# Weight loads, the eighth pair's split, a PSUM bank and a VectorE order, moved in a fused FFT and MLP kernel

**Profile.** The page is one execution under the profiler, slowest core; times in us unless marked ns, Lnnn a source line. Parts: engine busy times, 40 slices in busy tenths (PEclk is TensorE's granted clock), DMA queues, the critical chain, the costliest instruction groups (busy, mean ns, idle before and its releaser), DMA issues.

```text
span 1106.1 us, 13377 instructions
## 1 busy us (share of the span) xinstructions
PE 1095.0 (99%) x4798; PEld 883.2 (80%) x4798; DVE 755.2 (68%) x940; ACT 766.3 (69%) x1149; POOL 278.8 (25%) x215
## 2 busy tenths in 40 slices
PE   9999999999999999999999999999999999999998
PEld 4566888888888888888888788888888888888886
DVE  6899666666676666666687866666665665666665
ACT  0455688888888788788898765566566665666654
POOL 4857111111111111111398711120121121020000
PEclk9999999999999999999999999999999999999999
DMA  9664200200200100101211201001001101000000
GB/s 303 220 179 166 94 1 1 76 1 1 75 1 7 68 1 24 52 1 38 76 58 46 87 1 38 38 1 38 38 1 38 38 1 37 38 1 1 38 1 38
DMA packets 29330, 54.20 MB, mean 49 GB/s; under 512 B 3408, under 2 KB 19664, under 8 KB 29264
## 3 DMA queue, kind: packets, MB, share of 16 engines
q1 hardware_dynamic: 23648, 44.12, 11.8%
q10 hardware_dynamic: 5616, 9.22, 2.6%
HBM read 34.83 MB, written 18.51 MB: 48 GB/s over the span
## 4 chain that ended last, share of the span: by engine, by line
PE 89%; ACT 4%; DVE 3%; DMA 1%; issue 1%; POOL 1%; ACTq 0%; DVEq 0%
PE ps L473 43%; PE ps L464 13%; PE ps L462 13%; PE ps L463 13%; PE ps L426 2%; PE ps L394 2%; DMA w_raw<-w_dev 1%; DVE e L766 1%; PE ps L402 1%; PE ps L411 1%; ACT e L628 1%; ACT w_hi L600 1%; ACT e L630 1%; DVE g_lo L780 1%; PE ps L432 0%
## 5 line engine op out<-in xcount | busy, mean ns | idle before, releaser
L780 DVE TENSOR_TENSOR g_lo<-e,g_hi 128x502 fp32r<-128x502 f32 (+1 forms) x288 | 277.7, 992 | 135.1 <-ACT g_hi L663 135.1
L462 PE MATMUL ps<-op_hi,w_hi 128*128 128x502 f32 x672 | 261.9, 390 | 1.0 <-ACT ps L658 0.7
L464 PE MATMUL ps<-op_lo,w_hi 128*128 128x502 f32 x672 | 261.8, 390 | 0.0
L463 PE MATMUL ps<-op_hi,w_lo 128*128 128x502 f32 x672 | 261.2, 389 | 0.0
L473 PE MATMUL ps<-g_lo,w_hi 128*128 128x502 f32 x766 | 236.8, 390 | 0.8 <-DVE g_lo L780 0.6
L473 PE MATMUL ps<-g_hi,w_hi 128*128 128x502 f32 x766 | 235.6, 389 | 0.0
L473 PE MATMUL ps<-g_hi,w_lo 128*128 128x502 f32 x766 | 235.0, 388 | 0.0
L863 POOL TENSOR_TENSOR op_lo<-op_raw,op_hi 128x1004 fp32r<-128x1004 f32 (+1 forms) x48 | 100.5, 2093 | 476.4 <-ACT op_hi L608 476.4
L473 PEld LDWEIGHTS ps<-g_lo,w_hi 128*128 128x128 f32 x766 | 143.3, 188 | 31.7 <-DVE g_lo L780 3.2
L473 PEld LDWEIGHTS ps<-g_hi,w_lo 128*128 128x128 f32 x766 | 144.1, 188 | 29.2
L473 PEld LDWEIGHTS ps<-g_hi,w_hi 128*128 128x128 f32 x766 | 143.8, 188 | 29.4 <-ACT g_hi L663 0.6
(11 more groups left out here) (74 smaller groups left out, 1148.3 us busy)
## 6 DMA issues: line engine op xcount, KB each, us to landing
op_raw<-y SPq DMA_DIRECT2D x36, 251.0 KB, 3.6
x_ring<-x_dev SPq DMA_DIRECT2D x32, 192.0 KB, 4.4
y<-ystage SPq DMA_DIRECT2D x12, 502.0 KB, 2.9
out_dev<-ystage SPq DMA_DIRECT2D x11, 502.0 KB, 2.8
y<-ystage ACTq DMA_DIRECT2D x18, 235.0 KB, 2.4
f_ring<-f_dev SPq DMA_DIRECT2D x11, 384.0 KB, 6.1
w_raw<-w_dev ACTq DMA_DIRECT2D x16, 256.0 KB, 4.3
w_raw<-w_dev SPq DMA_DIRECT2D x16, 256.0 KB, 3.0
```

The source lines that it names most:

```text
L462: pe.matmul(out, w_hi[p][:, cols], hi, start=start, stop=False, skip_group_check=True)
L463: pe.matmul(out, w_lo[p][:, cols], hi, start=False, stop=False, skip_group_check=True)
L464: pe.matmul(out, w_hi[p][:, cols], lo, start=False, stop=True, skip_group_check=True).then_inc(done, 1)
L780: return dve.tensor_tensor(g_lo[:, tiles, :], e[:, tiles, :], f32(g_hi[:, tiles, :]), ALU.subtract)
```

**Timings so far.**

| what | value |
|---|---|
| median of 3 runs | 1109.56 us (1107.67 to 1110.45) |
| the profiled execution's own time | 1107.86 us |
| its span | 1106.1 us |
| PE busy | 1095.0 us (99%) |
| DVE, ACT, POOL busy | 755.2, 766.3, 278.8 us |
| PE waiting for the product of VectorE (L722), whole span | 2.9 us, 3 times, longest 2.0 |
| PE waiting for the copy of ScalarE (L658), whole span | 0.7 us, once |
| PE waiting for the sum of VectorE (L809), whole span | 0.3 us, once |
| POOL waiting for w_raw to land, 0 to 110 us | 18.8 us, 7 times, longest 5.5 |
| one cast of a weight pair on ACT (L600) | 1365 ns |

**Task.**

```python
def _attn_ref(x, filt_r, filt_i):          # x (2, 3008, 256), filters (1505, 256)
    X = np.fft.rfft(x, axis=1)
    F = (filt_r + 1j * filt_i)[None, :, :]
    return np.fft.irfft(X * F, n=x.shape[1], axis=1).astype(np.float32)

def _moe_ref(x, w_in, w_out):              # x (6016, 256), w_in (256, 2048), w_out (2048, 256)
    h = x @ w_in
    g = np.where(h > 0.0, h, 1.0 * (np.exp(np.minimum(h, 0.0)) - 1.0))
    return (g @ w_out).astype(np.float32)

def _moe2_ref(x, w_in, w_out):
    h = x @ w_in
    g = h * np.clip(h + 3.0, 0.0, 6.0) / 6.0
    return (g @ w_out).astype(np.float32)

# reference: attention, then moe, then moe2
```

**Modification.** The eighth pair leaves the group loop. The others are summed, cast and subtracted three groups later than before (`w_step`), while the loads of the first two are issued at groups 1 and 2 and each later one three groups ahead of its cast instead of two (`load_step`). GpSimd sums and subtracts the eighth pair after the group loop, and ScalarE casts it in unit 3. The last group's `part_r` writes bank 1, so it has no wait for `back_ready`; that bank is zeroed at the start too. VectorE makes the last group's products before the transposes of groups 29 and 30. In the first unit it evacuates the sixth piece after the sum into `h2[:, 0]` and the wait for `hi11` instead of before them.

```diff
+LATE_PAIR = PAIRS - 1
+LATE_UNIT = 3
@@
         def ps_r(i):
-            return ps[:, 6 + i % 2, :].rearrange("p (d k) -> p d k", k=K2P)
+            b = 1 if i == NG - 1 else 6 + i % 2
+            return ps[:, b, :].rearrange("p (d k) -> p d k", k=K2P)
@@
+        def load_step(p):
+            return p + 1 if p < 2 else w_step(p) - 3
+
         def w_step(p):
-            return 2 + 3 * p
+            return 5 + 3 * p
@@ part_r
-                if i >= 2:
+                if 2 <= i < NG - 1:
                     pe.wait_ge(back_ready, i - 1)
@@ ScalarE
             def load_w(p):
-                act.wait_ge(prod_ready, w_step(p) - 1)
+                act.wait_ge(prod_ready, load_step(p))
@@
                 for p in range(PAIRS):
-                    if i == w_step(p) - 2:
+                    if i == load_step(p):
                         load_w(p)
-                    if i == w_step(p):
+                    if i == w_step(p) and p != LATE_PAIR:
                         weight_hi(p)
@@ ScalarE, units
+                if u == LATE_UNIT:
+                    weight_hi(LATE_PAIR)
@@ VectorE
-            for b in range(2):
-                dve.memset(ps[:, 6 + b, :], 0.0).then_inc(zeroed, 1)
+            for b in (6, 7, 1):
+                dve.memset(ps[:, b, :], 0.0).then_inc(zeroed, 1)
@@
                 if i + 1 < NG:
                     if combined(i + 1):
                         combine(i + 1)
-                    else:
+                    elif i + 1 < NG - 1:
                         products(i + 1)
+                if i == NG - 3:
+                    products(NG - 1)
                 turn_r(i)
@@ VectorE, units
-                if u == 0:
-                    evac_end_piece(LAST_I + 5)
                 dve.wait_ge(p4_done, u + 1)
                 dve.tensor_tensor(h2[:, 0, :], bank(BANK_A), h2[:, 0, :], ALU.add).then_inc(h21_done, 1)
                 dve.wait_ge(hi11, u + 1)
+                if u == 0:
+                    evac_end_piece(LAST_I + 5)
                 low(TILE11).then_inc(lo11, 1)
@@ GpSimd
-                for p in range(PAIRS):
+                for p in range(LATE_PAIR):
                     if i == w_step(p) - 1:
                         weight_sums(p)
                     if i == w_step(p) + 1:
@@
+            weight_sums(LATE_PAIR)
+            weight_lo(LATE_PAIR)
             for s in range(2 * NS):
```

**After the run.** The kernel needs nearly the same time, 0.38% less.

The changed kernel took 1104.88 us (median of 6 runs, 1103.14 to 1106.68) against 1108.43 us for the kernel before on the same chip (1107.67 to 1110.45). The ratio is 0.9962, 95% interval 0.9953 to 0.9972: about 4.2 us less, from 3.1 to 5.2 (the two medians lie 3.55 us apart). The profiled execution took 1103.63 us and has a span of 1101.8 us, 4.3 us shorter than the one before.

What follows compares the result with a forecast made beforehand. TensorE was taken to set the end, so only places where it idles or runs slow can give time back. Sum: 1109.6 - 2.8 - 1.6 + 0.3 - 1.0 = 1104.5 us, range 1102.3 to 1107.5.

Steps and rivals of the forecast that it cites:

- main cause: First 44 us: GpSimd stands at a weight pair's sums, delaying signs VectorE's products need; removing the stall gives 2.8 us.
- the eighth pair for nothing: Units after the transform: the eighth pair's cast (1.37 us) falls where ScalarE has slack, so it costs nothing.
- a loss at the end of the transform: Last groups: VectorE still has three transposes, the last queued behind two others, and the warm-up waits; 0.3 us lost.
- the reason given for the cure: First 44 us: more groups between load issue and sums, so sums find their data and signs run on time; 2.8 us.
- the gain in the first unit: VectorE's second-half sum no longer stands behind a later piece; ScalarE's chain ends sooner, TensorE's 0.71 and 0.28 vanish: 1.0 us.
- a smaller wait for the third pair: First 44 us: this wait goes too; with most of the slow matmul stretch, 1.6 us together.
- The clock: Slow stretch, clock 0.88, matmul 1.65 us instead of 0.81: mostly gone without the stall, 1.6 us with a smaller wait.
- The strongest way to no gain: Transfers are the true limit: sooner groups wait for filters or x, 4.4 us come back, 1109 us; within 0.3%: 0.23.

Runs made afterwards that it cites:

- the order alone: Bank, products ahead of two transposes and moved piece of the first unit as changed, all weight steps as in the kernel before; 1107.43 us against 1108.83, ratio 0.9989.

**Why the prediction was right, and where it was not.**

The prediction was 1104.5 us (range 1102.3 to 1107.5), faster with a chance of 0.74; the changed kernel took 1104.88 us, ratio 0.9962 (0.9953 to 0.9972). The main cause was read correctly: GpSimd no longer stands at the weights' sums ahead of the filters' signs, which gave 4.74 us between the ways back of groups 0 and 11. Two steps were wrong (the eighth pair for nothing, and a loss at the end of the transform), the reason given for the cure was half right, and the gain in the first unit was a little larger than forecast. That the time came within 0.4 us is in part luck: the forecast was 5.1 us less than a median of 1109.6 for the kernel before, the comparison has 4.2 us less than 1108.4. A loss of 1.95 us that was not foreseen was mostly set off by gains larger than forecast, by 0.34, 0.69 and 0.22 us. A "way back" is the first matmul on `prod_r` of a group; the groups count from 0.

**Main cause, right: GpSimd stood at the sums of a weight pair ahead of the filters' signs.** In the kernel before, VectorE waited 2.05 and 2.95 us for signs of two filters, while GpSimd had waited 5.51 and 2.67 us for weights to land; TensorE in turn idled 0.46 and 1.97 us. In the changed kernel none of these waits is left. The prediction took 2.8 us for the stall up to the eighth group and 1.6 us for the slow matmuls and a smaller wait for the third pair after it, 4.4 us in all. The profiles have 4.74 us between the ways back of groups 0 and 11 (37.12 to 32.38): 2.85 up to the eighth group and 1.89 after it, of which 1.71 us is the slow stretch. A wait for the third pair was no part of it: GpSimd had none recorded at that pair's sums in the kernel before (36.98 us). With the changes to the weights' loads, sums and casts alone the kernel took 1105.67 us against 1108.83 us and had 4.71 us of this; with only the bank, the products' place and the moved piece it took 1107.43 us and had none of it (37.97 us).

**Its reason, half right.** The prediction said that the sums find their data, so the signs run on time. With the loads put back to two groups ahead of their casts and only the sums and casts left late, GpSimd still waited 5.70 us at the first sums, and the stretch was 32.36 us all the same. What cured the stall is that the sums moved behind the signs of three more groups; part of it may be that the second pair, loaded later, also landed 2.4 us quicker (6.4 us after its issue instead of 8.8), which no run separates. The longer lead guards the gain later: without it the kernel was 1.5 us slower between way back 11 and the second product of the first unit, 0.78 of it at the last group, whose signs came late after a wait of GpSimd for the first operands.

**The clock, right.** Before the change the matmul that followed TensorE's idle 1.97 us took 1.65 us where others took 0.81, and the granted clock of 30 to 44 us was 0.88: it was 0.50 from 32.5 to 35 us, which is 1.2 GHz instead of 2.4, and 1.00 again from 36 us on. In the changed kernel TensorE does not idle there, the same matmul takes 0.81 us and the clock is 1.00. The step to the next way back shows what it was worth: 4.51 us from the eighth group's to the ninth's before, 2.80 after. In the kernel with only the bank, the products' place and the moved piece changed TensorE idled 2.71 us, and the 1.65 us were there again.

**The eighth pair costs nothing, wrong.** The prediction weighed ScalarE's cast of 1.37 us against ScalarE's slack and left GpSimd's part out. The stretch of six units around it, from the second to the eighth, grew from 61.41 to 63.36 us, 1.95 us lost. GpSimd's subtraction and operand sums ran beside VectorE's instructions on `e` and `g_lo`, which took 2.48 us instead of 1.21 and 3.80 instead of 1.80, and TensorE waited 0.88 us for the low part of g. With the subtraction gone and the cast kept, the stretch was 61.42 us; with the cast moved to the first unit and the subtraction kept, 62.52; with the operand sums ahead of the subtraction, 62.46. So GpSimd's run is the cause; the cast adds to it only where the run is there, and the subtraction waits for the cast. Such a meeting by itself was harmless: in the kernel before, VectorE's instruction on `g_lo` at 152.12 us took 1.91 us instead of 0.67 beside a subtraction of GpSimd, and TensorE did not wait. Here several came one after another.

**The end of the transform, 0.3 us lost, wrong in sign.** It gained 0.39 us: from way back 11 to the second product of the first unit 65.19 us became 64.80, and 64.79 with the order alone. The step that failed is that the prediction counted only the queue of the three transposes. TensorE did wait for the second of them ahead of the first unit's warm-up, 0.40 us, as was said. But in the kernel before TensorE had waited 0.49 us (0.66 on the weight load) for VectorE's products of the last group, which stood behind a transpose; with the products made ahead of it that wait was gone, and the last way back came 0.66 us sooner after the one before (1.16 us instead of 1.82). From there to the second product of the first unit it was 0.27 us more (4.14 instead of 3.87). The prediction put this wait, the last of the three of TensorE for the products, at nothing. Whether the bank or the products' place gave it was not tested apart.

**The first unit, 1.0 us gained, right in mechanism.** The sum into `h2[:, 0]` came ahead of the moved piece, ScalarE's work on it started 1.21 us sooner after the unit's second product (9.31 instead of 10.52 us), and the stretch to the first copied product of the second unit fell from 14.31 to 13.09 us: 1.22 us. The recorded waits of 0.71 and 0.28 us had understated it; the waits of the weight loads in the same places were 1.13 and 0.42, of which 0.4 was left.

**The strongest way to no gain, small but real.** The prediction's rival was that the transfers would take the gain back. In the profile of the changed kernel they did not: TensorE has no recorded wait for x or a filter, and the DMA share in 44 to 57 us is 0.76 against 0.81 before. But in three others with the same loads (sums ahead of the subtraction, zeros for the low part, the cast in the first unit) TensorE waited 0.4 to 1.8 us in all for x, and the stretch from way back 0 to 11 took 33.1 to 34.0 us in place of 32.4. That this makes the spread of the changed kernel's runs (1103.14 to 1106.68) was not tested.

The terms of the profiles: 0.92 later at the start, by chance, then -4.74, -0.39, -1.22, +1.95, and -0.82 in the last 917 us (0.6 of it one wait for `g_lo` near 630 us, which two of eight profiles, this one among them, do not have) give -4.3 us, the difference of the spans.

**What to carry to other kernels.**

An engine that serves two masters in program order (here weights and signs) delays the urgent one by every wait for the other: place the patient task where enough of the urgent ones are already done, and only then care how far ahead its data is fetched. When work is moved out of a crowded stretch, price it on the engine that it will run beside, as here GpSimd's subtraction beside VectorE, not only by the slack of its own engine. Count every recorded wait of the limiting engine in the place that an edit touches: one of 0.49 us, left out, turned the sign of a step. Cut the span at equal instructions: gains and losses of one to two microseconds that cancel in the total stand apart there, and the weight loads can show a wait that the matmul rows do not (0.46 us against none, in the kernel with the cast in the first unit).

**What was not expected of the hardware.**

VectorE's instructions with two operands in SBUF and GpSimd's instructions did not share, they took turns: VectorE's instruction on `e` and `h`, from 149.41 us, ended at 151.89, which is 1.06 us after GpSimd's subtraction had ended at 150.83 (alone it takes 1.21); GpSimd's next, from 150.77, took 2.25 us instead of 1.27. VectorE's instruction with one operand in PSUM, from 151.81 us, ran beside that same GpSimd instruction in its usual 0.67 us. The Trainium skill, "SBUF — State Buffer", section "SBUF: two separate sides", states this for a GpSimd instruction that reads SBUF: it and a VectorE instruction with two SBUF inputs take one shared pair of ports as an exclusive lock, and whichever starts first has it for its whole instruction. The trace agrees: the 2.48 us of VectorE's instruction and the 2.25 us of GpSimd's next come out as a wait for the other's end and then 1.06 and 1.13 us of their own. A cast of ScalarE that had slack by itself (0.01 us lost over six units) added 0.84 us where VectorE was already late (62.52 against 63.36 us), partly by setting the time of GpSimd's subtraction, which waits for it.
